# Reordering the first units of gated attention ahead of a fused MLP: one product moved to another engine, fillers dropped

## What was changed

VectorE's first scan of unit 1 (`decay_to_end(1)`) goes from ahead of unit 0's masks to behind unit 0's `second_state`. The gate of k of unit 1 goes from VectorE to GpSimd, ahead of `part_decays(1)` there. The two fillers ahead of MLP1 are dropped. `least_decay` of units 0 and 1 goes from ahead of MLP1 into part 4 of unit 1. The two halves of `turn_blocks` run in parts 4 and 5 of the unit before, no longer in 5 and 6.

```diff
--- before.py
+++ after.py
@@ -524,7 +524,6 @@
             scores(1)
             turn_x(0)
             new_state(1)
-            keep_clock(2)
             for n in range(N1):
                 c, tokens, j = step(n)
                 if n == NATIVE:
@@ -876,9 +875,12 @@
                         normalize(u)
                     if at == 4 and u + 1 < UNITS:
                         gate_q(u + 1)
+                        if u == 1:
+                            least_decay(0)
+                            least_decay(1)
                         least_decay(u + 1)
-                    if at >= 5 and by_blocks(u + 1) and u + 1 < UNITS:
-                        turn_blocks(u + 1, range(2 * (at - 5), 2 * (at - 5) + 2))
+                    if 4 <= at <= 5 and by_blocks(u + 1) and u + 1 < UNITS:
+                        turn_blocks(u + 1, range(2 * (at - 4), 2 * (at - 4) + 2))
                     if at == 5 and u >= LEAD:
                         split_x(u)
 
@@ -894,13 +896,12 @@
             gate_k(0)
             decay_over_end(0)
             gate_q(0)
-            decay_to_end(1)
             dve.wait_ge(causal_loaded, 16)
             mask(0, 1)
             mask(0, 0)
             second_state(0)
+            decay_to_end(1)
             inverse(1)
-            gate_k(1)
             decay_over_end(1)
             gate_q(1)
             add_state(0)
@@ -908,8 +909,6 @@
             mask(1, 1)
             mask(1, 0)
             second_state(1)
-            least_decay(0)
-            least_decay(1)
             for n in range(N1):
                 c, tokens, j = step(n)
                 attention(3 * n)
@@ -1005,6 +1004,7 @@
             nc.gpsimd.memset(neghalf[:], -0.5).then_inc(pool_consts, 1)
             pool.wait_ge(pool_consts, 1)
             part_decays(0)
+            gate_k(1)
             part_decays(1)
             rstd(0)
             for n in range(N1):
```

## The program it belongs to

```python
f = 1.0 / (1.0 + np.exp(-f_logit))
for t in range(S):
    state = f[:, :, t, :, None] * state + np.einsum('bhd,bhe->bhde', k[:, :, t], v[:, :, t])
    y[:, :, t] = np.einsum('bhd,bhde->bhe', q[:, :, t], state)
# x: y as tokens x (heads * head size)
rms = np.sqrt(np.mean(x * x, axis=-1, keepdims=True) + 1e-06)
xn = x / rms * rms_g
g = xn @ w_gate
x = (g * (1.0 / (1.0 + np.exp(-g))) * (xn @ w_val)) @ w_out
h = np.maximum(x @ w_in, 0.0)
out = (h * h) @ w_out2
```

## Where the time went without the edit

| what | value |
|---|---|
| profiled execution, its own time | 937.83 us |
| its span | 936.2 us |
| PE / DVE / ACT / POOL busy | 923.7 / 506.1 / 347.3 / 143.7 us |
| granted TensorE clock, mean | 0.998 of full speed |
| first matmul of MLP1 starts | 18.12 us |
| end of the copy of unit 0's x by ScalarE | 17.55 us |

### Profiler output for the unedited kernel

How to read it: one execution, slowest core, us unless ns; L and a number is a source line. 1 busy time by engine, 2 the same in 40 slices (tenths; PEclk the granted TensorE clock), 3 DMA queues, 4 the chain that set the end, 5 groups by cost and what they waited for, 6 DMA issues and landing times.

```text
span 936.2 us, 16704 instructions
## 1 busy us (share of the span) xinstructions
PE 923.7 (99%) x6998; PEld 768.4 (82%) x6998; DVE 506.1 (54%) x992; ACT 347.3 (37%) x623; POOL 143.7 (15%) x151
## 2 busy tenths in 40 slices
PE   8999999999999999999999999999999999999996
PEld 7998888888888888888888888888888888888885
DVE  7887768868776777687222254333343343343331
ACT  5755333324333333432233343333333332332332
POOL 1157111111211111111014431010010010010000
PEclk9999999999999999999999999999999999999999
DMA  9932321112220311200033320110200201100101
GB/s 335 335 112 72 105 93 59 59 59 93 76 99 23 128 59 59 92 2 2 1 119 100 102 84 1 37 32 1 67 1 1 68 1 34 35 1 1 34 1 36
DMA packets 34721, 61.29 MB, mean 65 GB/s; under 512 B 2640, under 2 KB 20816, under 8 KB 34640
## 3 DMA queue, kind: packets, MB, share of 16 engines
q1 hardware_dynamic: 34208, 59.88, 19.3%
q10 hardware_dynamic: 432, 0.30, 0.1%
HBM read 50.72 MB, written 9.44 MB: 64 GB/s over the span
## 4 chain that ended last, share of the span: by engine, by line
PE 94%; issue 2%; DVE 2%; DMA 1%; POOL 0%; ACT 0%; SPq 0%; DVEq 0%; POOLq 0%
PE bank L468 31%; PE bank L507 21%; PE bank L583 21%; PE bank L488 16%; PE bank L412 1%; PE bank L383 1%; PE bank L437 1%; PE bank L417 1%; PE bank L444 1%; DVE wts L852 1%; DMA fqk<-in_qkf 1%; DVE fqk L762 0%; DVE att L799 0%; DVE fqk L747 0%; PE bank L397 0%
## 5 line engine op out<-in xcount | busy, mean ns | idle before, releaser
L468 PE MATMUL bank<-xp,wts 128*128 128x512 f32 (+1 forms) x1368 | 310.1, 378 | 1.1 <-DVE xp L840 0.8
L468 PEld LDWEIGHTS bank<-xp,wts 128*128 128x128 f32 x1368 | 241.6, 188 | 47.0 <-DVE xp L840 1.0
L583 PE MATMUL bank<-xp,wts 128*128 128x512 f32 x864 | 211.4, 389 | 0.0
L507 PE MATMUL bank<-hp,wts 128*128 128x512 f32 x864 | 211.1, 389 | 0.0
L507 PEld LDWEIGHTS bank<-hp,wts 128*128 128x128 f32 x864 | 162.2, 188 | 33.7
L583 PEld LDWEIGHTS bank<-xp,wts 128*128 128x128 f32 x864 | 162.2, 188 | 33.7
L653 ACT CAST hp<-hp_raw 128x512 fp32r<-128x512 f32 (+1 forms) x172 | 104.2, 606 | 201.0 <-DVE hp_raw L918 113.1
L939 DVE TENSOR_TENSOR hp_raw<-act_out 128x512 f32<-128x512 f32 x96 | 80.8, 842 | 178.7 <-ACT act_out L729 178.7
L858 DVE TENSOR_TENSOR hp<-hp_raw,hp 128x512 fp32r<-128x512 f32 (+1 forms) x172 | 119.3, 693 | 89.5 <-ACT hp L653 89.2
L488 PE MATMUL bank<-hp,wts 128*128 128x512 f32 (+1 forms) x684 | 160.0, 378 | 0.0
L488 PEld LDWEIGHTS bank<-hp,wts 128*128 128x128 f32 x684 | 120.8, 188 | 22.8
(11 more groups left out here) (66 smaller groups left out, 558.3 us busy)
## 6 DMA issues: line engine op xcount, KB each, us to landing
fqk<-in_qkf SPq DMA_DIRECT2D x24, 512.0 KB, 5.2
vn<-in_vt SPq DMA_DIRECT2D x24, 288.0 KB, 5.4
wts_raw<-in_w SPq DMA_DIRECT2D x12, 576.0 KB, 11.4
fqk<-in_qkf SPq DMA_DIRECT2D x24, 260.0 KB, 4.0
fqk<-in_qkf SPq DMA_DIRECT2D x24, 256.0 KB, 3.2
wts_raw<-in_w SPq DMA_DIRECT2D x16, 384.0 KB, 3.5
x2d<-x2s SPq DMA_DIRECT2D x6, 768.0 KB, 5.3
xp_raw<-x2d SPq DMA_DIRECT2D x6, 768.0 KB, 4.2
```

The source lines that it names most:

```text
L468: mm = nc.tensor.matmul(banks[bank][:, 0:tokens.size], wts[:, slot, wpart, bass.ts(t, P)], xp[c % 2][:, xpart, t, tokens], start=(i == 0), ...
L507: mm = nc.tensor.matmul(banks[ACC2[t]][:], wts[:, 2 * j + 1, wpart, bass.ts(t, P)], hp[(N1 + m) % HS][:, hpart, :], start=(j == 0 and i == 0),
L583: mm = nc.tensor.matmul(banks[UP2[m % 4]][:], wts[:, 2 * j, wpart, bass.ts(t, P)], xp[g % 2][:, xpart, t, :], start=(i == 0), stop=(i == 3 ...
```

## Timing with the edit

Change in run time: +0.2%.

The changed kernel takes 939.6 us (median of 22 runs, 938.15 to 941.91); the kernel before takes 937.78 us (22 runs, 937.18 to 938.43). The ratio is 1.002, with a 95% interval of 1.0014 to 1.0025: slower by about 1.8 us. The profiled execution took 938.8 us with a span of 937.2 us, 1.0 us more than before, so this one trace shows only a part of the 1.8 us.

A forecast was written before the change was run, and what follows sets the result against it. TensorE was taken to bound the kernel from about 60 us on, so only MLP1's start could move: from 18.12 to near 18.8 us, other parts worth little. Sum about +0.7 us (0.07%), giving 938.4 us, range 937.0 to 940.0.

The forecast's parts named there:

- The longer way to MLP1: Start of unit 1: k ready later on GpSimd delays MLP1's first matmul from 18.12 to near 18.8 us, about +0.7 us.
- the dropped fillers: Ahead of MLP1: alone they would have given back about 0.4 us; with ScalarE's copy later, they now hide nothing.
- the forecast's start of MLP1: Gate of k done near 15.6 us, then ScalarE's queue to 18.6; with handoffs MLP1 starts near 18.8 us.
- the band of 0.2%: Whole kernel: time within 0.2% of before, chance 0.82; faster by more 0.05, slower 0.13.
- The step that failed: Unit 1's gate of k on GpSimd: starts behind the scan near 13.8 us, takes 1.85 us, k ready near 15.6.
- ScalarE's queue: Behind k, in order: turn of k 0.66, copy 0.57, unit 2's first gate 1.26, copy of x 0.48, ending at 18.6 us.
- The masks' 0.25 us: Unit 0's masks and state, now ahead of unit 1's first scan, end some 0.25 us earlier, near 12.5 us.
- the forecast's slow side: TensorE's pause ahead of k's turn nears 2 us and its clock falls, or bunched transposes delay hidden tiles: 941 us; slower 0.13.
- The transposes and the smallest decays: Later units' k turns one gap earlier free nothing, bunching 2.4 us; smallest decays' 0.43 us move into VectorE's idle time, worth little.

## Review

### Why the direction was right and the size too small

**Main cause.** The change makes the kernel 1.8 us slower (939.6 against 937.78 us) because unit 1's first scan now waits for unit 0's masks, and so the gate of k, put on GpSimd, lands beside unit 1's second scan on VectorE. With that scan alone put back ahead of the masks, the kernel took 937.37 us, with no sign of the loss. From unit 0's second state to unit 1's scores the distance grew by 1.82 us; with only the gate put back on VectorE, 1.29 us of that stayed, so the late scan is the larger part of it. Behind the scores 0.79 us came back. Of the 1.8 us, 1.0 to 1.3 are a longer way to MLP1: 1.0 in the profiled execution, whose clock did not fall, 1.3 by the median of the sixteen of 22 runs with a mean granted clock above 0.995 (939.07 us; these are called undisturbed). The rest of the median comes from executions in which TensorE's granted clock fell to half behind the new pauses. That part varies: in a second set of eleven runs the median was 939.03 us, 0.1 us above its undisturbed runs.

**The longer way to MLP1: right in kind, mis-sized.** The forecast was +0.7 us at MLP1's first matmul; the trace has +1.0 (18.12 to 19.12 us), and the undisturbed runs are 1.3 us longer in all. From unit 0's second state to unit 1's scores the distance grew from 3.10 to 4.92 us. Behind the scores, the way to MLP1 shrank from 2.61 us (15.51 to 18.12) to 1.82 (17.30 to 19.12): +1.82 - 0.79 = +1.03 us. Of the 0.79 us, 0.52 lie between unit 1's new state and MLP1 (1.16 us before, 0.64 after), where the two fillers had stood; the other 0.27 lie ahead of the turn of x, since the normalized x was now ready in time. The forecast held that the dropped fillers now give nothing back; by these rows they gave back about half a microsecond, though no run drops them alone. That the forecast's start of MLP1, near 18.8 us, came near the measured 19.12 is thus partly luck: it left out 0.9 us of a longer scan and 0.8 us of a shorter way behind it. At 0.19% by the medians (interval 0.14 to 0.25%) the loss lies at the edge of the band of 0.2% on which the forecast put most of its chances.

**The step that failed: who waits when the product and the scan overlap.** The forecast priced the product at 1.85 us on GpSimd and left unit 1's second scan at its usual length, going by a place in the trace before where the scan had been issued first and the product 0.46 us behind it, at 46.62 us:

```profile
46.16 1.22 DVE L762 TENSOR_TENSOR_SCAN fqk<-fqk,restart 128x512 f32<-128x512 f32 x1
```

Here the product was first (14.02 us) and the scan second (14.21): the product took 1.26 us and the scan 2.14. So the delay fell on VectorE, whose gate of q, and with it the scores, stood behind the scan, and not on the turn of k and ScalarE's queue, which the forecast followed. ScalarE's queue was through with unit 2's first gate at 17.80 us, earlier than the forecast's 18.1, and its copy of x then waited 0.78 us for TensorE, whose turn of x stood behind the late scores. The Trainium skill, page "SBUF — State Buffer", section "Who interferes with whom", says that a VectorE instruction with two inputs in SBUF (the on-chip working memory) contends with a GpSimd instruction that reads SBUF, and that the order of issue decides which of the two blocks. The trace agrees: the scan, issued second, overlapped the product for 1.07 us (14.21 to 15.28) and took 0.92 us longer, and the small product of 0.20 us that GpSimd issued at 15.24 took 1.12 us, ending with the scan. With the gate put back on VectorE the scan took 1.21 us, and the distance to the scores fell by 0.53 us, from 4.92 to 4.39; the undisturbed median came down by more, from 939.07 to 938.13 us (by runs at 0.998 or more, from 938.84 to 938.05), and the difference of 0.3 to 0.4 us between trace and times is not resolved.

**The masks' 0.25 us were not there.** The forecast let unit 0's masks and second state end 0.25 us earlier, as no scan stood ahead of them. Unit 0's second state started at 12.38 us, before at 12.41. The masks did start 0.09 us earlier, but in this execution v landed later (new state at 10.73 us, before at 10.52), and the last two masks waited for it: in three other traces with the same order they start 0.75 us behind it, and 10.73 + 0.75 = 11.48 is 0.1 us behind the end of the first two.

**The clock was the forecast's slow side, and it happened in part.** The forecast gave 941 us if the granted clock fell behind a longer pause. Over the two sets of its runs (22 and 11), 9 of 33 executions of the changed kernel have a mean granted clock of 0.995 or less; their medians are 940.98 and 940.73 us, against 939.07 and 938.91 for the others. In a profiled one the granted clock stood at half from about 18.5 to 21.9 us, behind six microseconds in which TensorE was busy for 3.60 us (before: 4.88 in the same stretch). In another profiled execution of the same kernel TensorE was busy for 3.60 us there as well, and the clock stayed at 1.00. Five fillers in each pause, with the same path, left none of eleven runs above 940 us (median 939.1) and none at 0.995 or less; at 9 in 33 that is an outcome of about 3% by chance. Taking seven fillers out of the kernel with the early scan put eight of twelve runs at 0.993 or 0.994 and its median from 937.37 to 939.02 us, on different chips (1.4 us more when each is taken against the kernel before on its own chip; on the second one the kernel before has no run under 0.996). Wider pauses are thus shown to be enough; why one execution of a kernel falls and another doesn't is not shown. The Trainium skill, page "TensorE: Matmul & The Clock Gate", section "What's actually happening", knows two levels of the clock, half and full. The rows agree with 0.50 and 1.00; a value between, as 0.76, is the mean of a stretch in which the clock changed, by the rows on either side of it.

**The transposes and the smallest decays: right.** The forecast held that moving them is worth next to nothing. Alone, these two parts took 937.32 us against 937.69 before, not told apart, and TensorE waited 0.2 us in all between 60 and 435 us.

### What to carry to other kernels

Before a product is moved to an idle engine, look at what it will run beside: with the scan early, the product on GpSimd ran beside the masks, slowed nothing, and the kernel took 937.37 us, not told apart from 937.69 before; with the scan late it ran beside a scan and cost the path half a microsecond. When a duration is taken from elsewhere in the trace, look at which of the two overlapping instructions was issued first, because here the second one paid both times (the scan 2.14 us in place of 1.22, the product 1.85 in place of 1.26). And before a step on TensorE's path is delayed, look at what TensorE does meanwhile: pauses off the path, opened by taking out seven fillers, cost about 1.5 us of median, with the clock at half in the profiled execution, and in some executions only, so one profile need not show it.

### What the runs showed of the hardware that was not expected

Falls of the clock differ in length: the granted clock was at half from about 18.0 to 21.4 us and from 18.5 to 21.9 us in two profiles, but from 15.3 to 25.5 us in that of the kernel without the seven fillers. And with the same 3.60 us of TensorE's work in the six microseconds up to 18 us, one execution of the changed kernel kept its clock and another lost it. Start times in the first 15 us also move by up to 1 us between executions with the arrival of the first loads (unit 0's second state started at 12.4 to 13.4 us in kernels that do the same until then), so distances inside one trace are safer than times from the span's start.
